# Scores of neighbouring tokens: from 48x64 matmuls on TensorE to products and sums on VectorE

## What was changed

For steps 2 to 5 the two visits of level 0 go from TensorE. The host also passes k and r with tokens on partitions (`kt`, `rt`), r moved by one token (`rn`, even rows the next token's r, odd rows zero), a row of u (`ub`) and a column that is 1 on odd tokens. VectorE forms r\*u\*k and rn\*k, each a product over 768 columns, sums them over 48, joins them and multiplies them into the mask straight into A. These run in unit c-1, in tiles 6 and 10 to 15. The loads of KU and RU become loads of kt and rn (384 KB instead of 448 KB), rt is added, and ScalarE has no product with u in these steps. In units 2 to 5 ScalarE rounds g.

```diff
-    AT_STEP = (-5, -4, 0, 5, 7, 10, 12, 13, 14, 15, 17, 19, 23, 20, 25)
+    AT_STEP = (0, 5, 7, 10, 12, 13, 14, 15, 17, 19, 23, 20, 25)
+    def visits_of(c):
+        return STEP if c == 1 else STEP[2:]
+    NEAR_AT = {6: (("own_u", 0), ("own_u", 1)), 10: (("own", 0), ("own_sum", 0)), 11: (("own", 1), ("own_sum", 1)),
+               12: (("next_kw", 0),), 13: (("near", 0), ("near_sum", 0)), 14: (("near", 1), ("near_sum", 1)),
+               15: (("next_r", 0), ("joined", 0), ("joined", 1), ("placed", 0), ("placed", 1))}
-    ROUNDED = 1 * NT
+    def rounded_by_act(i):
+        return i < NT or 2 * NT <= i < NC * NT
-    U_AT = {N: (9, 8, 12) if N == 0 else (11, 11, 13) for N in range(NC - 1)}
+    U_AT = {0: (9, 8, 12)}
...
# SyncE: kt takes the place of k in KU, rn is put where v of this group will lie
+                def load_kt(c, g):
+                    sp.wait_ge(kv_filled, 2 * (c - 1) + g + 1)
+                    sp.dma_start(kt_of(g), kt_in[c - 2][:, g * P * D:(g + 1) * P * D]).then_inc(loaded_kt[g], 16)
+                def load_rn(c, g):
+                    sp.wait_ge(ya_filled, 2 * (c - 1) + g + 1)
+                    sp.wait_ge(kv_filled, 2 * (c - 1) + g + 1)
+                    sp.dma_start(rn_of(g), rn_in[c - 2][:, g * P * D:(g + 1) * P * D]).then_inc(loaded_rn[g], 16)
...
                     if N in MOVED:
-                        if c < NC:
-                            load_ru(c, 0)
                         move_y(N, 0)
                         read_x(N, 0)
                         move_y(N, 1)
-                        if c < NC:
-                            load_ru(c, 1)
+                    if c < NC:
+                        load_rn(c, 0)
+                    if N in MOVED:
                         read_x(N, 1)
+                    if c < NC:
+                        load_rn(c, 1)
...
# VectorE, near_terms(c, task, g), without its waits
+ own_u:    rows = rt[:, g] as [128, 2, 384];  rows = rows * ub            # tensor_tensor, 768 columns
+ own:      rt[:, g] = rt[:, g] * kt_of(g)
+ own_sum:  own[:, g, :, 0] = sum over e of rt[:, g]                       # tensor_reduce, 768 -> 16
+ near:     rn_of(g) = rn_of(g) * kt_of(g)
+ near_sum: near[:, g] = sum over e of rn_of(g)
+ joined:   own[:, g, :, 1] = own[:, g, :, 0] * odd + near[:, g]
+ placed:   A[:, 8g:8g+8] = mask * own[:, g] broadcast                     # tensor_tensor, 1024 columns
+ next_kw:  next_k(c, 0, BOTH), next_w(c, 0, BOTH)
+ next_r:   next_r(c, 0, BOTH)
...
# VectorE, prelu
-                    if i >= ROUNDED:
+                    if not rounded_by_act(i):
                         dve.wait_ge(g_ready, i + 1)
                         nc.vector.tensor_copy(hi, g32).then_inc(gh_ready, 1)
...
# VectorE, at the end of tile f of unit N
+                        if 1 <= N < NC - 1:
+                            for task, g in NEAR_AT.get(f, ()):
+                                near_terms(N + 1, task, g)
```

More of the change, by code:

```diff
@@ L4, with attention_then_two_mlps @@
 from concourse import mybir
-def attention_then_two_mlps(nc, r, k, w, v, u, masks_in, eye, w1, w2, alpha, y_mid, x1, out):
+def attention_then_two_mlps(nc, r, k, w, v, u, masks_in, eye, w1, w2, alpha, kt_in, rt_in, rn_in, ub_in, odd_in, y_mid, x1, out):
     f32 = mybir.dt.float32
@@ L38, in attention_then_two_mlps, with near_at @@
     AT_SECOND = (-8, -6, 0, 4, 8, 11, 13, 14, 15, 16, 19, 21, 22, 24, 25)
-    AT_STEP = (-5, -4, 0, 5, 7, 10, 12, 13, 14, 15, 17, 19, 23, 20, 25)
+    AT_STEP = (0, 5, 7, 10, 12, 13, 14, 15, 17, 19, 23, 20, 25)
[4 more added lines that the diff above has]
+               15: (("next_r", 0), ("joined", 0), ("joined", 1), ("placed", 0), ("placed", 1))}
+    def near_at(c, g):
+        return 2 * (c - 2) + g + 1
     def turned_by_pe(c):
@@ L58, in attention_then_two_mlps @@
     for c in range(1, NC):
-        for x, at in zip(STEP, AT_SECOND if c == 1 else AT_STEP):
+        for x, at in zip(visits_of(c), AT_SECOND if c == 1 else AT_STEP):
             SLOTS.setdefault((c, at) if at >= 0 else (c - 1, at + 2 * NT), []).append((c, x))
@@ L91, in scored_at @@
     def scored_at(c, l, g):
+        if c > 1:
+            return 4 * LV + 2 * (LV - 1) * (c - 2) + 2 * l
         return 2 * LV * c + g + 1 if c and l == 0 else leveled(c, l, g)
@@ L136, in attention_then_two_mlps @@
         y_written, x_read = sem("y_written"), [sem("x_read_0"), sem("x_read_1")]
+        loaded_kt, loaded_rt, loaded_rn = ([sem(f"loaded_{n}_{g}") for g in BOTH] for n in ("kt", "rt", "rn"))
+        loaded_ub, loaded_odd = sem("loaded_ub"), sem("loaded_odd")
+        own_u, own_made, own_summed = sem("own_u"), sem("own_made"), sem("own_summed")
+        near_made, near_summed, near_joined = sem("near_made"), sem("near_summed"), sem("near_joined")
         xh_ready, xl_ready = sem("xh_ready"), sem("xl_ready")
@@ L179, in attention_then_two_mlps @@
             x32 = sbuf(attention, "x32", [128, KW, 256])
+            rt = sbuf(attention, "rt", [128, 2, P * D])
+            ub = sbuf(attention, "ub", [128, 2 * NQ * D])
+            odd = sbuf(attention, "odd", [128, 1])
+            own = sbuf(attention, "own", [128, 2, P, 2])
+            near = sbuf(attention, "near", [128, 2, P])
             masks = sbuf(attention, "masks", [128, TB + 4 * TB // 2])
@@ L238, in x_cols, with kt_of, rn_of @@
             return x[c % 2][:, :, (2 * g + n) * C:(2 * g + n + 1) * C]
+        def kt_of(g):
+            return KU[:, g * TOK // 2:g * TOK // 2 + P * D]
+        def rn_of(g):
+            return V[:, 8 * g:8 * g + 8].rearrange("p q e -> p (q e)")
         def moved_x(g):
@@ L295, in load_k, with load_rt @@
                     load(K[0:PP], rows_of(k, c, g), c, g, loaded_k)
+                def load_kt(c, g):
+                    sp.wait_ge(kv_filled, 2 * (c - 1) + g + 1)
+                    sp.dma_start(kt_of(g), kt_in[c - 2][:, g * P * D:(g + 1) * P * D]).then_inc(loaded_kt[g], 16)
+                def load_rt(c, g):
+                    if c > 2:
+                        sp.wait_ge(own_summed, near_at(c - 1, g))
+                    sp.dma_start(rt[:, g], rt_in[c - 2][:, g * P * D:(g + 1) * P * D]).then_inc(loaded_rt[g], 16)
+                def load_rn(c, g):
+                    sp.wait_ge(ya_filled, 2 * (c - 1) + g + 1)
+                    sp.wait_ge(kv_filled, 2 * (c - 1) + g + 1)
+                    sp.dma_start(rn_of(g), rn_in[c - 2][:, g * P * D:(g + 1) * P * D]).then_inc(loaded_rn[g], 16)
                 def load_ku(c, g):
@@ L315, in load_v @@
                         sp.wait_ge(kv_filled, 2 * (c - 1) + g + 1)
+                    if c > 1:
+                        sp.wait_ge(near_summed, near_at(c, g))
                     load(V[:], v[c].rearrange("p (q e) -> p q e", q=P)[:, 8 * g:8 * g + 8], c, g, loaded_v)
@@ L391, in _ @@
                 load_r(1, 1)
+                sp.dma_start(ub[:], ub_in).then_inc(loaded_ub, 16)
+                sp.dma_start(odd[:], odd_in).then_inc(loaded_odd, 16)
                 for N in range(1, N1 - 1):
@@ L395, in _ @@
                         for g in BOTH:
+                            load_rt(c, g)
+                        for g in BOTH:
                             load_k(c, g)
                         for g in BOTH:
-                            load_ku(c, g)
+                            load_kt(c, g)
                             load_w(c, g)
                     if N in MOVED:
-                        if c < NC:
-                            load_ru(c, 0)
                         move_y(N, 0)
@@ L405, in _ @@
                         move_y(N, 1)
-                        if c < NC:
-                            load_ru(c, 1)
+                    if c < NC:
+                        load_rn(c, 0)
+                    if N in MOVED:
                         read_x(N, 1)
[L409 to L413, removed]
+                    if c < NC:
+                        load_rn(c, 1)
                         for g in BOTH:
-                            load_ru(c, g)
+                            load_r(c, g)
+                        for g in BOTH:
                             load_v(c, g)
-                            load_r(c, g)
                     store(N, x1[N - 1])
@@ L542, in copy_kk @@
                     act.wait_ge(kk_filled, 2 * c + g + 1)
+                    if c > 1:
+                        act.wait_ge(own_made, near_at(c, g))
+                        act.wait_ge(near_made, near_at(c, g))
                     for a in range(2):
@@ L614, in both_signs @@
                         split_hi(i + 3)
-                    if i < ROUNDED:
+                    if rounded_by_act(i):
                         round_g(i)
@@ L794, in low_x, with near_terms @@
                                                 x_cols(xh, c, g, n).bitcast(f32), ALU.subtract).then_inc(xl_ready, 1)
+                def near_terms(c, task, g):
+                    j = near_at(c, g)
+                    if task == "own_u":
+                        if j == 1:
```

(49 more changed lines are left out.)

## What the kernel has to compute

```python
# B, H, S, D = 4, 8, 768, 48
for t in range(S):
    kt, vt, rt, wt = k[:, :, t], v[:, :, t], r[:, :, t], w[:, :, t]
    cur = einsum('bhd,bhe->bhde', u[None] * kt, vt)
    y[:, :, t] = einsum('bhd,bhde->bhe', rt, state + cur)
    state = wt[:, :, :, None] * state + einsum('bhd,bhe->bhde', kt, vt)
x = y.transpose(0, 2, 1, 3).reshape(3072, 384)
h = x @ w_in;  g = maximum(h, 0) + alpha * minimum(h, 0);  x = g @ w_out      # d_ff = 2048
h = x @ w_in2; g = h * clip(h + 3, 0, 6) / 6;              out = g @ w_out2   # d_ff = 2048
```

## Where the time went without the edit

| what | value |
|---|---|
| time, median of 3 (lowest to highest) | 951.68 us (949.32 to 952.13) |
| the profiled execution's own time | 950.4 us |
| its span in the trace | 948.5 us |
| TensorE busy | 929.1 us (98%) |
| VectorE busy | 581.3 us (61%) |
| ScalarE busy | 315.8 us (33%) |
| TensorE in the chain that ended last | 86% |
| mean granted TensorE clock | 0.993 |

### Its profile

The page is one execution under the profiler, slowest core; times in us unless marked ns, Lnnn a source line. Parts: engine busy times, 40 slices in busy tenths (PEclk is TensorE's granted clock), DMA queues, the critical chain, the costliest instruction groups (busy, mean ns, idle before and its releaser), DMA issues.

```text
span 948.5 us, 23711 instructions
## 1 busy us (share of the span) xinstructions
PE 929.1 (98%) x10660; PEld 777.4 (82%) x10660; DVE 581.3 (61%) x887; ACT 315.8 (33%) x612; POOL 49.6 (5%) x38
## 2 busy tenths in 40 slices
PE   7989999999999999999999999999999999999998
PEld 5879888888888887888888888888888888888887
DVE  6877958756765876488456884545445444445443
ACT  5665452435154334524332321222122212212211
POOL 0000000000000000000007740000000000000000
PEclk7999999999999999999999999999999999999999
DMA  7891070045016303600134230010010100000000
GB/s 188 232 231 46 10 223 36 4 154 145 34 45 192 96 3 115 181 35 3 37 103 152 94 117 1 0 68 1 1 67 1 66 1 1 34 1 0 34 1 34
DMA packets 28885, 66.06 MB, mean 70 GB/s; under 512 B 3088, under 2 KB 12816, under 8 KB 28784
## 3 DMA queue, kind: packets, MB, share of 16 engines
q1 hardware_dynamic: 28784, 64.54, 22.5%
HBM read 51.95 MB, written 12.58 MB: 68 GB/s over the span
## 4 chain that ended last, share of the span: by engine, by line
PE 86%; DMA 1%; ACT 1%; DVE 0%; issue 0%; DVEq 0%; ACTq 0%
PE banks L1127 39%; PE banks L1143 38%; PE banks L1000 4%; PE banks L1050 2%; PE banks L1027 1%; PE banks L1013 1%; DMA A<-in_r_dram 1%; PE banks L1161 0%; ACT A L536 0%; ACT Yt L556 0%; DVE A L749 0%; DVE S L785 0%; DVE S L787 0%; ACT A L472 0%; PE banks L1083 0%
## 5 line engine op out<-in xcount | busy, mean ns | idle before, releaser
L1143 PE MATMUL banks<-gh,wsp 128*128 128x512 f32 (+1 forms) x1236 | 394.0, 376 | 1.4 <-issue 1.2
L1143 PEld LDWEIGHTS banks<-gh,wsp 128*128 128x128 f32 x1236 | 228.1, 188 | 43.7 <-issue 1.4
L1143 PE MATMUL banks<-gl,wsp 128*128 128x512 f32 (+1 forms) x618 | 230.4, 373 | 0.0
L874 DVE SCALAR_TENSOR_TENSOR pos<-pos,banks 128x512 f32<-128x512 f32 x96 | 66.1, 688 | 174.9 <-ACT pos L621 174.9
L621 ACT ACTIVATE pos<-banks,three 128x512 f32<-128x512 f32 x96 | 66.3, 690 | 286.8 <-PE banks L1127 286.8
L1127 PE MATMUL banks<-xh_even,wsp 128*128 128x512 f32 (+1 forms) x672 | 153.5, 364 | 0.2 <-DVE wsp L850 0.2
L1127 PE MATMUL banks<-xh_odd,wsp 128*128 128x512 f32 x576 | 147.8, 392 | 0.0
L858 DVE SCALAR_TENSOR_TENSOR pos<-neg,minus_slopes,pos 128x512 f32<-128x512 f32 (+1 forms) x112 | 78.5, 701 | 97.1 <-ACT pos L612 96.9
L1143 PEld LDWEIGHTS banks<-gl,wsp 128*128 128x128 f32 x618 | 116.4, 188 | 19.6
L1127 PEld LDWEIGHTS banks<-xh_even,wsp 128*128 128x128 f32 x672 | 114.2, 188 | 19.9 <-DVE wsp L850 0.4
L1127 PEld LDWEIGHTS banks<-xh_odd,wsp 128*128 128x128 f32 x576 | 107.0, 188 | 22.3
(11 more groups left out here) (88 smaller groups left out, 640.5 us busy)
## 6 DMA issues: line engine op xcount, KB each, us to landing
stage<-in_w_dram SPq DMA_DIRECT2D x32, 384.0 KB, 3.5
K<-in_k_dram SPq DMA_DIRECT2D x12, 448.0 KB, 3.8
W<-in_w_dram SPq DMA_DIRECT2D x12, 448.0 KB, 4.0
R<-in_r_dram SPq DMA_DIRECT2D x12, 448.0 KB, 7.6
KU<-in_k_dram SPq DMA_DIRECT2D x11, 448.0 KB, 4.1
A<-in_r_dram SPq DMA_DIRECT2D x11, 448.0 KB, 4.6
V<-in_v_dram SPq DMA_DIRECT2D x12, 384.0 KB, 7.6
xin<-x_dram SPq DMA_DIRECT2D x6, 768.0 KB, 5.0
```

The lines of the kernel that those rows point to most:

```text
L874: nc.vector.scalar_tensor_tensor(out=pos[:, j], in0=pos[:, j], scalar=6.0, in1=psum[i % HR], op0=ALU.min, op1=ALU.mult).then_inc(g_ready, 1)
L1143: last = nc.tensor.matmul(psum[YBANK + window][:, 0:n], w_[a][:, window * 128:(window + 1) * 128], g_[b], start=(f == 0 and j == 0), stop= ...
```

## Expected

TensorE was taken to set the time (busy 86.0 of 86.0 us in a whole unit), with VectorE's added work mostly hidden. 951.7 - 10.6 for the visits + 2 given back in step 2 = 943 us, range 940 to 949.

## On the chip

Change in run time: +1.7%.

| | before | changed |
|---|---|---|
| time, median (lowest to highest) | 950.95 us (949.32 to 952.13) | 967.68 us (964.3 to 969.02) |
| ratio to before, 95% interval | | 1.0172 (1.0139 to 1.0204) |
| span of the profiled execution | 948.5 us | 967.1 us |
| VectorE / ScalarE busy | 581.3 / 315.8 us | 590.0 / 337.3 us |
| mean granted TensorE clock | 0.993 | 0.974 |

A forecast was written before the change was run, and what follows sets the result against it.

The forecast's parts named there:

- A visit of level 0 costs TensorE 1.33 us, eight of them 10.6 us: TensorE, two visits in each of four steps: removing them was to take 10.6 us off the end.
- In units 2 to 4 VectorE has room, 62 us of 83, so the new work stays hidden: VectorE, units 2 to 4: busy time was to go from 59 to about 62 us of 83, staying hidden.
- 12.3 us of added work: VectorE, per step: five operations over 768 columns and one over 1024 per group, with small joins some 12.3 us.
- ScalarE's rounding takes 6.8 us a unit off VectorE: Wide units: VectorE loses the rounding, 6.8 us; ScalarE, busy 34 of 86 us, has room for it.
- Unit 1 is the tight place: Second half of unit 1: VectorE needs 21.4 of 22.7 us; step 2 gives back 1.5 to 2.5 us.
- the 2.65 saved: TensorE time saved by the removed visits, 2.65 us a unit, step 2's share falling in unit 1.
- The strongest way to the other side: Rival, four units: VectorE late by 3.5 us a unit beyond TensorE's lead, against 2.65 saved, 955 us; slower overall 0.05.
- The round trip for the rounded part: Part of the 955 us rival: g's round trip to ScalarE helps make VectorE late in each of four units.
- The late rn: Loads of rn come behind the move of y; expected some us before tiles 13 and 14, late in the rival.

## Afterwards

### Why the prediction was wrong

The main cause: at the end of units 1 to 4 VectorE's copy of the last third of the MLP's result to y2T came behind 2.7 us of new work (joins and placed products) and the backlog of the tiles before: at the end of unit 2 it started 5.2 us after its data were there. TensorE cannot start the third window of the next unit's first tile until that bank is copied. It stood 4.2, 2.5, 2.1 and 3.1 us, 11.9 us in all, and ran at 1.2 GHz for up to ten microseconds behind these gaps. Three runs show it from three sides: with the joins and placed products moved behind the copy the kernel took 949.7 us instead of 967.7; with nothing moved but the copy itself, to ScalarE, it took 946.5 us; and the kernel before, given 5.0 us of idle products in front of the copy, went from 950.5 to 978.9 us.

Point by point:

- **A visit of level 0 costs TensorE 1.33 us, eight of them 10.6 us: right.** With level 0 of these four steps left out and nothing put in its place the kernel took 939.9 us beside 950.5, which is 10.6 us (9.6 to 12.5 by the ratio's interval).
- **In units 2 to 4 VectorE has room, 62 us of 83, so the new work stays hidden: this is the step that failed.** The busy time was about right (61.0 us in a stretch of 90), but it is a mean. The additions lie in tiles 6 and 10 to 15, and the list is worked off in order, so the question was what comes right behind them. In the kernel before, at the end of unit 2, the copy was done at 236.9 us and TensorE needed the bank at about 239.4 us (the third window's first matmul, by the starts of its row): a slack of 2.5 us, against 12.3 us of added work. That slack could be read before; the forecast never looked at it.
- **ScalarE's rounding takes 6.8 us a unit off VectorE: wrong in kind.** VectorE must have the rounded part for its next operation, so it stood 0.69 us a tile for it where it had worked 0.43 us: 11.0 us of a unit against 6.8. In the kernel before that alone costs nothing (1.0006, 0.999 to 1.0023), as there is slack. In the version whose placed products come later, VectorE's own rounding was worth 6 to 7 us (0.9966 to 0.9905, and to 0.989 when timed again), and in the one where ScalarE copies, 4 us. In the changed kernel itself it gave 2 to 4 us with overlapping intervals: the four waits came to 10.8 us in place of 11.9, and behind three of them the clock still fell.
- **The clock was not in the sum.** Feeding TensorE matmuls that nobody reads during the waits kept its granted clock at 1.00, and the time fell from 967.7 to 956.2 us: 11 to 14 us of the loss were clock. The granted clock of the changed kernel says about the same: 0.66, 0.50, 0.66 and 0.66 over the ten microseconds behind the four waits, an estimated loss of 15.2 us. The Trainium skill says of this, in TensorE: Matmul & The Clock Gate, Part 1, that "the default state is throttled, and activity releases the throttle"; the 0.53 granted behind a gap of 2.5 us and the 1.00 with the gap filled agree. By rows of this kernel, nine matmuls take 4.14 us in place of 2.04.
- **Unit 1 is the tight place: half right.** Its wait is the longest (4.2 us), and it is where the version with later placed products and VectorE's rounding still waits 1.4 us. But it was to be the only one, and to cost about 2 us. VectorE's load there was not above the forecast: it was busy 19.5 of the 25 us from 125 to 150 us, where 21.4 of 22.7 had been worked out (25 less the 2.65 saved would be 22.35).
- **The strongest way to the other side, 3.5 us a unit and 955 us:** the size of the waits was near (3.0 us a unit), their reason only in part. The round trip for the rounded part was a small share of them, as undoing it left 10.8 us. The late rn never showed, VectorE did not wait for it. And the low clock, which took the time past 955, was missing.

The account: -10.6 us for the visits, +11.9 us of waiting for the copy, and the clock, +11 to 14 us by the run with the waits filled or +15.2 by the granted clock. The sum is +12 to +17 us, measured +16.4 by the ratio. The two profiled executions lie 18.6 us apart; 1.5 us of that is already there when the last tile of unit 0 ends (86.7 and 88.2 us), and why is open. Waits for the mask of level 2 (2.6 us with the placed products later, about 3 us where ScalarE copies) are no term of this sum: from 88 to 515 us the changed kernel waits 0.7 us for masks, as the kernel before does.

### What to carry to other kernels

Work moved to an engine that is 70% busy is hidden only if nothing the bottleneck needs stands behind it in that engine's list: find the next handover after the new work (a bank, a buffer) and compare its slack with the work added, place by place. Count the clock behind a gap too: here a wait of TensorE of 2 to 4 us cost its length and then 3.4 to 5.0 us of clock. Handing an operation to another engine frees the first one only if it does not need the result at once.

### What the runs showed of the hardware

- After waits of 2.1 to 4.2 us TensorE ran at 1.2 GHz for six to ten microseconds (0.53 mean from 246 to 256 us), though it was busy throughout that stretch. With the placed products later it did so after a wait of 1.6 us. Waits of 0.9 to 1.4 us in the same places left the clock at 1.00 (1.4 us with the rounding back on VectorE too, 1.2 us with the rounding alone undone). The length alone does not settle it. With the products on GpSimd a wait of 1.3 us at 243 us, three microseconds behind another of 0.6 us, was followed by 0.50 from 246 us, while one of 2.9 us at 89.5 us was followed by 1.00. With the gaps filled by matmuls of 384 columns the clock stayed at 1.00.
- GpSimd does not run beside VectorE for free. With the products on GpSimd the kernel took 956.8 us. Elementwise VectorE operations from SBUF to SBUF that began during a product were held to about its end: a rounding 2.03 us instead of 0.43, a scalar_tensor_tensor 1.80 us instead of 0.75. A copy from PSUM was not (0.68 us), nor was a sum, tensor_reduce (0.95 us at 229.8 us, beside a product of 2.5 us). That this made the whole kernel slower is argued from these rows; no run separates it. The Trainium skill names this in GPSIMD Engine Reference, 8. Key points: the two share their SBUF interfaces and contend when VectorE has two SBUF inputs or a mode that takes both ports. The trace agrees, and in it the wait lasts to about the end of GpSimd's operation.
